# Computing q k^T on all four quarters of the tensor array, with a second copy of q and k for half of the units

### Which function is being tuned?

```python
k_n = k / (norm(k) + 1e-6)
for t in range(768):                       # per batch and head
    y[t] = q[t] @ state
    v_old = state.T @ k_n[t]
    state = state + beta[t] * outer(k_n[t], v[t] - v_old)
x = y, as 3072 tokens x 384
h = relu(x @ w_in)                         # 384 -> 2048
x2 = (h * h) @ w_out                       # 2048 -> 384
g = max(x2 @ w1, x2 @ w2, x2 @ w3)         # 384 -> 768
out = g @ w_out2                           # 768 -> 384
```

### What does the change do?

For units 4 to 7 of each group of 8, k and q are loaded a second time, to the other half of the partitions: k into a new tile `kd`, q into the part of `qa` in which the masked product is put later. The first half of the matrix instructions reads the old places, the other half the new ones, and all four quarters are used in turn. The results of the late units lie in the second bank, so the mask step reads the banks in another order and takes a mask written out for four units. The tile `xt` goes away; its data are put into the unused partitions of `ob`. Each chunk has two more loads of k and two more of q.

```diff
         "sw": ([P, 2 * WIDE + CH - HD], F32, 1), "v_t": ([P, WIDE], F32, 1), "d_t": ([P, WIDE], F32, 1),
-        "fz": ([P, PAIRS, CH], F32, 2), "f1": ([P, PAIRS, HALF], F32, 2), "xt": ([P, PAIRS, HALF], F32, 1),
+        "fz": ([P, PAIRS, CH], F32, 2), "f1": ([P, PAIRS, HALF], F32, 2), "kd": ([P, ROWS, CH], F32, 1),
         "ob": ([P, PAIRS, HALF], F32, 2), "cg": ([P, PAIRS, CH], F32, 1), "y67": ([P, BATCH, STEPS, CH], F32, 1),
...
         "norm_all": ([P, CYCLES * UNITS], F32, 1), "c_all": ([P, CYCLES * UNITS], F32, 1),
-        "c_swap": ([P, CYCLES * UNITS], F32, 1), "mask": ([P, CH], F32, 1)}
+        "c_swap": ([P, CYCLES * UNITS], F32, 1), "mask": ([P, 4, CH], F32, 1)}
     main = allocate(nc, shared | win_t | wout_t | acts | lent | scan)
...
     zero, one = d.units_t[:, 0:1], d.units_t[:, 1:2]
+    xt = d.ob[0]
 
...
 
+        def late_features(a, c, r):
+            at = c % 2 * PAIRS + r * ROWS
+            return a[c // 2, :, :, at + ROWS // 2:at + ROWS, :].rearrange("h e u t -> e h u t")
+
         def place_half(queue, i, h):
...
 
+            def load_k_late(c):
+                if c == 0:
+                    sp.wait_ge(s.kd_zero, 1)
+                else:
+                    sp.wait_ge(s.qk_done, c)
+                for r in range(2):
+                    sp.dma_start(by_head(d.kd[half(1 - r, HD)]), late_features(kT, c, r)).then_inc(s.kd_in, 16)
+
             def load_k_first(c):
...
                     sp.dma_start(by_head(d.qa[half(r, HD), r]), features(qT, c, r)).then_inc(s.q_in, 16)
+                    sp.dma_start(by_head(d.qa[half(1 - r, HD), r])[:, :, ROWS // 2:], late_features(qT, c, r)).then_inc(s.q_in, 16)
 
...
             sp.wait_ge(s.qa_zero, 1)
+            load_k_late(0)
             load_q(0)
...
             sp.dma_start(rows_of[2][:], kn[2]).then_inc(s.rows_in2, 16)
+            load_k_late(1)
             load_q(1)
...
             place_last_heads(0)
+            load_k_late(2)
             load_q(2)
...
                 load_k(cb)
+                load_k_late(cb)
                 load_q(cb)
...
                 if a < LAST:
+                    load_k_late(cb + 1)
                     load_q(cb + 1)
...
             for h in range(2):
-                part = d.mask[half(h), :]
+                part = d.mask[half(h)]
                 nc.gpsimd.affine_select(out=part, in_=part, compare_op=ALU.is_ge, fill=1.0, base=0,
-                                        pattern=[[-1, CH]], channel_multiplier=1).then_inc(s.mask_ready, 1)
+                                        pattern=[[0, 4], [-1, CH]], channel_multiplier=1).then_inc(s.mask_ready, 1)
             pool.wait_ge(s.mask_ready, 3)
             pool.wait_ge(s.cg_ready, 2)
+            nc.gpsimd.memset(d.kd[:], 0.0).then_inc(s.kd_zero, 1)
             nc.gpsimd.memset(d.kg[:], 0.0).then_inc(s.kg_zero, 1)
...
                 pe.wait_ge(s.kz_in, 32 * (c + 1))
-                pe.wait_ge(s.q_in, 32 * (c + 1))
+                pe.wait_ge(s.q_in, 64 * (c + 1))
                 if c == 0:
...
                     pe.wait_ge(s.d_ready, c + 1)
-                for p in range(PAIRS):
-                    for r in range(2):
-                        at = (p + ROWS * r) % PAIRS
-                        last = nc.tensor.matmul(square_out(b0, at, 1 - r), d.kz[half(r), at, :], d.qa[half(r), r, at, :], start=True, stop=True)
+                pe.wait_ge(s.kd_in, 32 * (c + 1))
+                for g in range(ROWS):
+                    for r, late in ((0, 0), (1, 0), (1, 1), (0, 1)):
+                        at = slot(g // 4, 4 * late + g % 4)
+                        rows_at = half(1 - r if late else r)
+                        k = d.kd[rows_at, g, :] if late else d.kz[rows_at, at, :]
+                        last = nc.tensor.matmul(bank[half(1 - r), b0 + late, g * CH:(g + 1) * CH], k, d.qa[rows_at, r, at, :], start=True, stop=True)
                 last.then_inc(s.qk_done, 1)
...
                 low = slice(64 * h + HALF, 64 * h + 64)
-                return nc.tensor.matmul(bank[64 * h:64 * h + HALF, b, p * HALF:(p + 1) * HALF], d.xt[low, p, :],
+                return nc.tensor.matmul(bank[64 * h:64 * h + HALF, b, p * HALF:(p + 1) * HALF], xt[low, p, :],
                                         d.fz[c % 2][low, p, HALF:CH], start=True, stop=True)
...
                     part = half(1 - h)
-                    nc.vector.tensor_tensor(d.qa[part, h], squares(b0, part), d.mask[part].unsqueeze(1).broadcast_to([64, PAIRS, CH]),
+                    nc.vector.tensor_tensor(d.qa[part, h].rearrange("p (h o j) t -> p h o (j t)", h=2, o=2),
+                                            bank[part, b0:b0 + 2, :].rearrange("p o (h n) -> p h o n", h=2),
+                                            d.mask[part].rearrange("p j t -> p (j t)").unsqueeze(1).unsqueeze(1).broadcast_to([64, 2, 2, 4 * CH]),
                                             ALU.mult).then_inc(s.a_ready, 1)
...
                     part = slice(64 * h + HALF, 64 * h + 64)
-                    nc.scalar.activation(d.xt[part].rearrange("p u i -> p (u i)"), bank[part, b, :], ACT.Copy).then_inc(s.xt_ready, 1)
+                    nc.scalar.activation(xt[part].rearrange("p u i -> p (u i)"), bank[part, b, :], ACT.Copy).then_inc(s.xt_ready, 1)
 
```

More of the change, by code:

```diff
@@ L218, in build @@
         s = named({name: ctx.enter_context(nc.semaphore(name)) for name in (
-            "units_ready kz_zero kt_zero kg_zero qa_zero fz_zero nz_zero sw_zero mask_ready "
+            "units_ready kz_zero kd_zero kt_zero kg_zero qa_zero fz_zero nz_zero sw_zero mask_ready "
             "beta_in rows_in0 rows_late0 rows_in1 rows_in2 rows_in ssq_ready root_ready norm_link c_ready cs_in "
-            "kz_in kt1_in kt2_in kt3_in kg_in q_in kn_in v_in fz_in0 fz_in1 ob_in0 ob_in1 f1_in0 f1_in1 "
+            "kz_in kd_in kt1_in kt2_in kt3_in kg_in q_in kn_in v_in fz_in0 fz_in1 ob_in0 ob_in1 f1_in0 f1_in1 "
             "kk_done cg_ready b0_stored o0_stored b_stored o_stored solb_in sol_link dve_link solved fs_stored ns_stored "
```

### What did one profiled run look like?

The page is one execution under the profiler, slowest core; times in us unless marked ns, Lnnn a source line. Parts: engine busy times, 40 slices in busy tenths (PEclk is TensorE's granted clock), DMA queues, the critical chain, the costliest instruction groups (busy, mean ns, idle before and its releaser), DMA issues.

```text
span 912.0 us, 20936 instructions
## 1 busy us (share of the span) xinstructions
PE 840.1 (92%) x9148; PEld 714.6 (78%) x9148; DVE 437.9 (48%) x664; ACT 266.1 (29%) x465; POOL 257.4 (28%) x369
## 2 busy tenths in 40 slices
PE   1265789999999999999999999999999999999998
PEld 1264568878888888878888888878988888898988
DVE  7925766665656565646355444443323231323231
ACT  2111542233224222332243234441222121122221
POOL 3159628814950693078100003520000000000000
PEclk9857889999999999999999999999999999999999
DMA  7989773174344345422612062102010102020000
GB/s 189 192 159 198 177 170 94 46 162 130 105 109 103 91 106 125 98 66 70 136 37 72 7 160 69 52 7 64 20 50 9 61 1 70 1 70 0 35 1 35
DMA packets 130972, 76.28 MB, mean 84 GB/s; under 512 B 96832, under 2 KB 112704, under 8 KB 130880
## 3 DMA queue, kind: packets, MB, share of 16 engines
q1 hardware_dynamic: 128096, 72.74, 32.7%
q10 hardware_dynamic: 2784, 2.20, 0.8%
HBM read 53.18 MB, written 20.45 MB: 81 GB/s over the span
## 4 chain that ended last, share of the span: by engine, by line
PE 86%; DVE 5%; DMA 3%; SPq 3%; ACT 1%; issue 1%; ACTq 0%; DVEq 0%
PE psum L73 26%; PE psum L77 25%; PE psum L74 25%; PE psum L629 2%; PE psum L714 2%; SPq L359 2%; PE psum L721 1%; PE psum L641 1%; PE psum L700 1%; DVE sol_f L114 1%; PE psum L645 1%; PE psum L650 1%; PE psum L614 1%; DMA raw_win<-in_w_in 1%; DMA dram_b<-cg_first 1%
## 5 line engine op out<-in xcount | busy, mean ns | idle before, releaser
L1033 DVE TENSOR_TENSOR sq<-relu 128x512 f32<-128x512 f32 x96 | 78.2, 814 | 135.0 <-ACT relu L1178 134.9
L77 PE MATMUL psum<-x_lo,wb 128*128 128x512 f32 x324 | 126.1, 389 | 0.0
L74 PE MATMUL psum<-x_hi,wb 128*128 128x512 f32 x324 | 126.1, 389 | 0.0
L73 PE MATMUL psum<-x_hi,wb 128*128 128x512 f32 x324 | 126.0, 389 | 0.0
L108 POOL TENSOR_TENSOR sol_tmp<-sol_b,sol_f 128x31 f32<-128x31 f32 (+15 forms) x155 | 90.8, 586 | 117.2 <-DMA sol_b<-dram_b 105.5
L73 PE MATMUL psum<-x_hi,win 128*128 128x512 f32 x288 | 116.2, 403 | 7.8 <-ACT x_hi L1168 7.1
L1178 ACT ACTIVATE relu<-psum 128x512 f32<-128x512 f32 x96 | 57.4, 598 | 206.8 <-PE psum L77 206.7
L73 PE MATMUL psum<-sq_hi,wout 128*128 128x512 f32 x288 | 114.8, 399 | 1.0 <-DVE sq_lo L1038 1.0
L77 PE MATMUL psum<-x_lo,win 128*128 128x512 f32 x288 | 113.4, 394 | 0.5 <-DVE x_lo L1022 0.5
L77 PE MATMUL psum<-sq_lo,wout 128*128 128x512 f32 x288 | 113.1, 393 | 0.5 <-issue 0.5
L74 PE MATMUL psum<-x_hi,win 128*128 128x512 f32 x288 | 113.3, 393 | 0.0
(11 more groups left out here) (103 smaller groups left out, 1214.3 us busy)
## 6 DMA issues: line engine op xcount, KB each, us to landing
kz<-in_kT SPq DMA_DIRECT2D x24, 192.0 KB, 3.5
v_t<-in_vn SPq DMA_DIRECT2D x12, 384.0 KB, 3.5
qa<-in_qT SPq DMA_DIRECT2D x24, 192.0 KB, 3.8
nz<-in_kn SPq DMA_DIRECT2D x24, 192.0 KB, 4.4
x2T<-x SPq DMA_DIRECT2D x6, 768.0 KB, 4.1
x_raw<-x2T SPq DMA_DIRECT2D x6, 768.0 KB, 5.1
out_dram<-o_t SPq DMA_DIRECT2D x24, 192.0 KB, 1.9
raw_wb<-in_w SPq DMA_DIRECT2D x18, 192.0 KB, 4.3
```

The source lines that it names most:

```text
L73: nc.tensor.matmul(out, lhs_hi, rhs_hi, start=first, stop=False)
L74: nc.tensor.matmul(out, lhs_lo, rhs_hi, start=False, stop=False)
L77: return nc.tensor.matmul(out, lhs_hi, rhs_lo, start=False, stop=last)
L1033: nc.vector.tensor_tensor(d.sq[:], d.relu[:], d.relu[:], ALU.mult).then_inc(s.sq_ready, 1)
```

### How long did it take before?

| | before |
|---|---|
| median of 3 runs | 913.17 us |
| the profiled execution, its own time | 913.83 us |
| its span in the profile | 912.0 us |
| tensor engine busy | 840.1 us (92%) |
| vector / scalar / gpsimd busy | 437.9 / 266.1 / 257.4 us |
| chain that ended last: tensor engine | 86% |
| chain that ended last: sync queue, DMA | 3%, 3% |
| mean granted clock of the tensor engine | 0.968 |
| DMA share and rate from 0 to 97 us | 0.84, 178 GB/s |
| q k^T matrix instructions (L629) | 768, 27.3 us busy |
| k k^T matrix instructions at the granted full clock (L614, `kg`) | 512, 9.5 us busy |

### What was expected?

The prediction took the tensor engine as the bound from about 100 us on, busy for 92% of the span. Its sum was 913.2 - 9.3 (chunks 2 to 11) - 1.6 (chunk 1) + 1.5 (added loads) = 903.8 us, range 901.5 to 907.0.

### Did it help?

New time over old: 0.9956, so close to no change.

The changed kernel takes 909.83 us (median of 8 runs, 906.6 to 912.09) against 913.12 us of before beside it (8 runs, 910.57 to 915.3). The ratio is 0.9956, with a 95% interval of 0.9937 to 0.9974: faster by 0.26 to 0.63%, about 4 us, where 9.4 us were forecast.

What follows compares the result with a forecast made beforehand.

Steps and rivals of the forecast that it cites:

- The price of the product on four quarters: q k^T from 2.03 to 1.10 us per chunk, 0.93 us less for each of chunks 2 to 11: 9.3 us.
- The price of the one in the slow start: q k^T of chunk 1, at a lower clock in the start: from 3.54 to 1.9 us, 1.6 us less.
- The loss to the added loads: Four more DMA issues per chunk on the sync queue, about 0.45 us each: loss of 1 to 2 us near 95 us.
- the pause before 44 us: Sync queue in the start: added issues before 44 us were to fall into a pause of 5 us.
- The named way to the other side: Loads delay the start 2 us per chunk in four chunks, quarters bring only 0.5 us: near 915 us; chance of slower 0.04.

### Why was the prediction wrong?

The forecast was 903.8 us with a range of 901.5 to 907.0 us; measured were 909.83 us. The direction was right, the size was not: about 4 us were gained where 9.4 us were forecast.

**The price of the product on four quarters was right.** It was priced at 1.10 us in place of 2.03 us, from the k k^T product of the same shape. It measured 1.06 us, and each of the ten products from chunk 2 on gave back about 0.9 us. The price of the one in the slow start was right as well: it became 1.5 us shorter where 1.6 us were forecast, but it started 0.9 us later. As time of the kernel the gain was smaller than the 10.9 us of the forecast: with the four quarters alone, without any second load (half of the products then multiply zeros), the kernel took 904.94 us, 0.95% (8.7 us, interval 7.3 to 10.1) less than before. Why up to 2 us of what the products save do not reach the end was not found.

**The loss to the added loads was mis-sized, and that is the main cause of the missing microseconds.** The forecast took 1.5 us for it, about as much as chunk 1 gains, and placed all of it in the first 95 us. With the loads alone and the old product the kernel took 920.34 us, 7 us more than before; on top of the new product they cost 5.1 us (ratios to the kernel before of 0.9961 with them and 0.9905 without, in the same comparison). The loss is not spread over the chunks: with second loads for chunks 5 to 11 only the kernel took 904.76 us, as with none, and with second loads for chunks 0 to 4 only 908.76 us.

**What the estimate left out is how the sync queue is loaded up to 205 us.** It looked at the pause before 44 us and at single places, and said that in later cycles the queue waits most of the time. For the chunks from 5 on the second loads indeed cost nothing. But near 180 us, ahead of the second cycle of the attention after the start, the queue's fixed order carries the store of the solve's result, the loads of it and the next load of k, and there was no room in it. Four more issues at about 0.47 us, 1.9 us in all, stand ahead of that store. The stretch of the queue from the loads at 176 us to that load of k took 24.5 to 25.0 us in the four profiles that have second loads in it, and 22.1 to 23.1 us in the four that have none in it. In the first four the tensor engine waited 0.4 to 1.2 us for that k, in none of the others. The load of k itself came 3.2 us later than without second loads (200.78 for 197.56 us). That the place of the loads and not the sum of their bytes did this was shown with the same loads issued elsewhere in the queue: 907.29 us (ratio 0.9925 for 0.9956 and 0.9961), no wait for k, and the product that had waited for it 3.5 us earlier. In the start the loads cost a pause of 0.6 to 2.0 us ahead of the q k^T product of chunk 1, which begins as the last load of q lands.

**Two things were in no term; one of them cost time.** The gpsimd fill of the next solve, moved by the late queue, fell on the vector engine's split of x: 3.63 us instead of 1.93 us. By the Trainium skill, page "SBUF — State Buffer", section "SBUF: two separate sides", a vector instruction with two inputs in SBUF and a gpsimd instruction that reads SBUF need the same port pair, which is locked for a whole instruction, so that the later one blocks; both are of that kind here, and the lengths agree with that. As the chain of waits shows it, this took nothing from the end by itself, since the tensor engine waited for the load of k behind it in any case.

The other is the clock. Near 390 us the tensor engine's granted clock fell to the lower level, 1.2 GHz, after a pause of 2.0 us, and that stage took 2.0 us more than before, 0.5 us of it the longer pause. Of the 5.0 us between the profiles of the changed kernel and of the one with quarters alone, 2.4 us arise before 204 us, 2.0 us in that stage and 0.6 us elsewhere. The clock fell in four of the five profiles that had both the new product and second loads, and in none of the three others. With one or two profiles for each kernel this doesn't show that it belongs to the change. It does not seem to hang on second loads under way at that time: with second loads for chunks 0 to 4 only there were none, and it fell; with those for chunks 5 to 11 only it held. A pause of 1.82 us kept the clock and one of 1.81 us lost it, and what makes the pause, which the kernel before has too, was not found. This part stays open.

**The named way to the other side** was that the loads push the start back by 2 us in each of the first four chunks, with an end near 915 us. It had the right place in part: the loss hangs on the loads of the first five chunks, but it was 5.1 us and not 8, and 2.0 us of it arise only near 390 us. It was taken as the unlikely case, and its other half, that four quarters would bring only 0.5 us, did not happen.

### What carries over to other kernels?

A load that costs the busy engine nothing can still cost a slot in a queue with a fixed order. Before adding issues, list for each the stores and loads that stand behind it and ask which of them lead to a load that the busy engine needs (here from the store of the solve's result to the next load of k), and take the queue's gaps between two fixed points as the budget, not its waits over the whole run. A change that makes the bounding engine faster should be checked against the second chain, since the gain ends where the two meet: here the faster engine waited 0.4 to 1.2 us, in two profiles, for a load that had been in time before.

### What did the runs show of the hardware?

- The same 64 matrix instructions of 64x64 took 2.03 us on two diagonal quarters and 1.06 us on all four. Both orders alternate between the halves of the rows. What differs is the use of the other column halves, and with it the tile from which half of the k comes and the order of the banks written; these were not varied one by one.
- An issue on the sync queue mostly takes 0.4 to 0.7 us, in a loaded stretch more: four block stores at 105.92 us took 7.45 us (6.45 us in the kernel before). By the Trainium skill, page "DMA: Bandwidth & Descriptors", section "Issuing engines are not separate DMA queues", the issue time is usually small beside the DMA itself. The rows agree (0.5 us beside 3.1 us to landing for `kd`), and still the queue set the time at the boundary near 204 us, where the issues add up in order while the landings overlap.
- After a pause of 1.8 to 2.4 us in a busy stretch the granted clock fell to 1.2 GHz in four profiles (0.57 over the 4 us behind the pause in the changed kernel) and held in a fifth; after 1.50 to 1.55 us it held in three.
- Three subtractions of 128x512 on the vector engine took 3.62 to 3.63 us when a gpsimd fill of 128x1024 (1.96 us) fell on them, and 1.89 to 1.93 us otherwise.
